# Zero-padded keys for the score products of a chunked recurrence, in a fused kernel of recurrence and two MLPs

## The chip, the cores and the metric

One Trainium2 chip, one of its cores. The metric is the device time of one execution in microseconds (us), lower is better. All data is float32; the MLP products run in the form of float32 that the profile calls fp32r, each value split into a rounded part and a rest.

## The reference

A gated linear recurrence over 768 tokens for 4 batches and 8 heads of 48 channels, then two MLPs on the 3072 tokens.

```python
for t in range(S):
    kt, vt, rt = (k[:, :, t], v[:, :, t], r[:, :, t])
    cur = np.einsum('bhd,bhe->bhde', u[None] * kt, vt)
    y[:, :, t] = np.einsum('bhd,bhde->bhe', rt, state + cur)
    state = w[None, :, :, None] * state + np.einsum('bhd,bhe->bhde', kt, vt)
...
x = attn_out, as (3072 tokens, 384)
h = x @ w_in;  x = (h * np.tanh(np.log1p(np.exp(h)))) @ w_out      # 384 -> 2048 -> 384
h = np.maximum(x @ w_in2, 0.0);  out = (h * h) @ w_out2            # 384 -> 2048 -> 384
```

## The kernel before

**Tiles.** The 768 tokens are cut into 6 tiles of 128 (index j). In a tile each of the 4 batches (b) has 4 pairs of heads (p), so a tile has 16 units (u = 4b + p), and unit n = 16j + u counts them over the whole program: 96 in all. MLP work on a tile is on its 512 tokens (4 batches of 128), in 16 slices f of the hidden width, which go in groups of 4.

**A unit.** The keys and the receptances of a pair lie by channel: head 0 in partitions 0 to 47, head 1 in 64 to 111, zeros between and behind. `make_hats` (L816) on VectorE scales them by powers of the decay, for a whole batch at once (`rt`, `kt`, 128x512). Then, on TensorE:
- `unit_first` (L1133) makes the scores of both heads, `unit_scores` (L1118): one matmul for each head, with 48 rows of the array each, head 0 into bank `a_ps` and head 1 into bank `b_ps`; and the outer product for the state, `unit_outer` (L1131), into `a_ps` behind the scores.
- VectorE multiplies each head's scores with a 128x128 mask into `at_sb` (`mask_scores`, L856, two operations a unit), and adds the outer product to the state (`update_state`, L868, two operations).
- `unit_last` (L1140) multiplies the receptances by the old state (L1156) and the masked scores by the values (L1161) into `y_ps`.

A product of two plain float32 operands is two passes on the array, each with a weight load of its own: a matmul of the code is two MATMUL and two LDWEIGHTS rows in the trace (a transpose is one).

**Order.** Each engine's program is written out by hand. In tile 0 the units run alone, with filler products that keep TensorE running (`idle_products`). The units 16 to 23 go among the first MLP slices. From unit 24 on there is a fixed pattern, a group: four `up_step`s of MLP 1 (nine 512-column matmuls each, L1179 to L1181), transposes of a batch that is ready (L1094), then four times `unit_first`, `down_step` (nine 512-column matmuls, L1192 and L1196), `unit_last`: one batch for each group. Batch (5, 3) ends the units, at about 472 us; the second half is MLP alone. The last 8 units have no outer product (`keeps_state`).

**Buffers.** `a_ps` and `b_ps` serve every unit: scores of unit n may be written when unit n-1 is masked (`pe.wait_ge(masked, n)`, L1114), and the outer products alternate between two column ranges of `a_ps`. `unit_last` of unit n waits for its mask, one `down_step` behind its `unit_first`. In a group VectorE runs: two masks, an update, the hats of the next batch, a mask, an update, four `gated` (L888), a mask, an update, the row sums of the next batch (`diag_sum`, L829), an update, `take_y` (L839), four `rest_g` (L896).

Of the kernel before, what the change touches and what calls it, by code (L numbers as in the profile page):

```python
# [8 lines left out]
ALU = mybir.AluOpType  # L9
# [5 lines left out]
P = 128  # L15
BATCH, HEADS, SEQ, HD = 4, 8, 768, 48
DM, DF = HEADS * HD, 2048
CHUNK = 128
TILES = SEQ // CHUNK
TOK = BATCH * CHUNK  # L20
PAIRS = HEADS // 2
HPAD = 64
# [31 lines left out]
def build(nc, loads, w_rows, u_rows, natural, weights1, weights2, out, stepped):  # L54
    with ExitStack() as ctx:
# [46 lines left out]

        zeros = at_sb[:, 0, 1, :]

        room = x2_sb[:, :, :, :].rearrange("p a b c -> p (a b c)")

        def carve(start, *shape):
# [77 lines left out]
        def loaded(j, b):  # L185

            if isinstance(j, int) and j == 0 and b >= 2:
                return first_loads[b - 2]
            return ring[:, b % 2, :]
# [10 lines left out]

        def banks(j, u):

            b, p = divmod(u, PAIRS)
            first, second, y = a_ps, b_ps, y_ps
            if isinstance(j, int) and j == 0:
                if u % 2 == 0:  # L210
                    first, second = acc[0], acc[1]
                if b % 2:
                    y = acc[2]
            kv0 = CHUNK + 2 * HD * (u % 2)
            kv = first[:, kv0:kv0 + 2 * HD]
            if isinstance(j, int) and j == 0:
                kv = h_ps[u % 2][:, 0:2 * HD]
            return [first[:, 0:CHUNK], second[:, 0:CHUNK]], kv, y
# [33 lines left out]
        def keeps_state(j, u):  # L252
            return not last_tile(j) or u < AHEAD
# [500 lines left out]
        def _(dve):  # L754
# [58 lines left out]
                dve.wait_ge(down, FT * (TILES - 1) + f + 1)  # L813
                nc.vector.tensor_copy(w_sb[:, 0, f, :], w2_stage[:, s * WCOLS:(s + 1) * WCOLS]).then_inc(w_round, 1)  # L814

            def make_hats(j, b):  # L816
                wait_loaded(dve, j, b)
                rt = loaded(j, b)[:, RT0:RT0 + PAIRS * CHUNK].rearrange("p (a t) -> p a t", a=PAIRS)
                kt = loaded(j, b)[:, KT0:KT0 + PAIRS * CHUNK].rearrange("p (a t) -> p a t", a=PAIRS)
                nc.vector.tensor_tensor(rt, rt, pw_sb[:, :, 0:CHUNK], ALU.mult)  # L820
                nc.vector.tensor_tensor(kt, kt, pi_sb[:, :, :], ALU.mult).then_inc(hats, 1)

            def diag_sum(j, b):
                n = BATCH * j + b
# [7 lines left out]
            def take_y(j, b):  # L832
                n = BATCH * j + b
                dve.wait_ge(av, PAIRS * (n + 1))
                dve.wait_ge(dv, n + 1)
                if not is_start(n):

                    dve.wait_ge(y_t, n)
                nc.vector.tensor_tensor(y_sb[:, :], banks(j, b * PAIRS)[2][:, 0:DM], dv_sb[:, :],  # L839
                                        ALU.add).then_inc(y_done, 1)  # L840
# [8 lines left out]
            def mask_scores(j, u):  # L849
                n = UNITS * j + u  # L850
                dve.wait_ge(unit, n + 1)
                if not (isinstance(n, int) and n < 2):

                    dve.wait_ge(av, n - 1)
                for i in range(2):
                    op = nc.vector.tensor_tensor(at_sb[:, u % 2, i, :], banks(j, u)[0][i], mask[:, :], ALU.mult)  # L856
                op.then_inc(masked, 1)
# [89 lines left out]
                    rest_x(0, b - 1)  # L947
            mask_scores(1, 0)
            take_y(0, BATCH - 1)
            rest_x(0, BATCH - 1)  # L950
            dve.wait_ge(state, 2 * UNITS)
            for u in range(1, 6):
# [24 lines left out]
            def first_tile_group():  # L977

                rest_x(1, 1)
                mask_scores(1, 8)  # L980
                mask_scores(1, 9)
                update_state(1, 8)
                make_hats(1, 3)
                gated(0, 4)
                gated(0, 5)
                mask_scores(1, 10)
                update_state(1, 9)
                gated(0, 6)
                gated(0, 7)
                rest_g(0, 4)  # L990
                rest_g(0, 5)
                mask_scores(1, 11)
                update_state(1, 10)
                rest_g(0, 6)
                rest_g(0, 7)
                diag_sum(1, 3)
                update_state(1, 11)
                take_y(1, 2)

            def mlp1_tile(j):  # L1000
                for i in range(GROUPS):

                    if is_start(j) and i == 0:
                        first_tile_group()
                        continue
                    now, passed = batch_at(j, i)
                    tile, group = (j, i + 1) if i < GROUPS - 1 else (j + 1, 0)
                    following = batch_after(*now) if now and not (last_tile(now[0]) and now[1] == BATCH - 1) else None
                    units = [(now[0], PAIRS * now[1] + p) for p in range(PAIRS)] if now else None
                    if passed:  # L1010
                        rest_x(*passed)
                    if now:
                        mask_scores(*units[0])
                        mask_scores(*units[1])
                        if keeps_state(*units[0]):
                            update_state(*units[0])
                    if following:
                        make_hats(*following)
                    if now:
                        mask_scores(*units[2])  # L1020
                        if keeps_state(*units[1]):
                            update_state(*units[1])
                    for k in range(2 * i, min(2 * i + 2, KT)) if last_tile(j) else ():
                        round_x2(TILES, k, 0)
                        rest_x2(TILES, k, 0)
                    if last_tile(j) and tile is j and i:
                        for m in range(GROUP):
                            round_w2(GROUP * (i - 1) + m)
                    for f in range(GROUP * group, GROUP * (group + 1)):
                        if last_tile(j) and tile is not j:  # L1030
                            squared(tile, f)
                            round_w2(GROUP * (i - 1) + f)
                        else:
                            gated(tile, f)
                    if now:
                        mask_scores(*units[3])
                        if keeps_state(*units[2]):
                            update_state(*units[2])
                    if following:
                        diag_sum(*following)  # L1040
                    if now:
                        if keeps_state(*units[3]):
                            update_state(*units[3])
                        take_y(*now)
                    if not (last_tile(j) and tile is not j):
                        for f in range(GROUP * group, GROUP * (group + 1)):
                            rest_g(tile, f)
# [25 lines left out]
        def _(pe):  # L1073
# [20 lines left out]
                    op = nc.tensor.transpose(y_parts(j, b)[:, g, :], y_sb[:, g * P:(g + 1) * P], ident[:, :])  # L1094
                op.then_inc(y_t, 1)

            def unit_scores(j, u):

                b, p = divmod(u, PAIRS)
                n = UNITS * j + u  # L1100
                scores = banks(j, u)[0]
                rt = loaded(j, b)[:, RT0 + p * CHUNK:RT0 + (p + 1) * CHUNK]
                kt = loaded(j, b)[:, KT0 + p * CHUNK:KT0 + (p + 1) * CHUNK]
                if isinstance(n, int) and n < PAIRS:
                    pe.wait_ge(hats, n + 1)
                elif p == 0:
                    pe.wait_ge(hats, BATCH * j + b + PAIRS)
                if isinstance(n, int) and n == 1:

                    pe.wait_ge(turned, 2 + PAIRS)  # L1110
                if not (isinstance(n, int) and n < 2):


                    pe.wait_ge(masked, n - 1 if isinstance(j, int) and j == 0 else n)  # L1114
                    pe.wait_ge(state, 2 * (n - 1 if keeps_state(j, u) or u == AHEAD else STATES))
                for i in range(2):
                    rows = slice(HPAD * i, HPAD * i + HD)
                    op = nc.tensor.matmul(scores[i], kt[rows, :], rt[rows, :], start=True, stop=True)  # L1118
                if isinstance(n, int) and 2 <= n < UNITS + 2:
                    idle_products(6, h_ps[u % 2][:, 2 * P:4 * P])  # L1120
                return op
# [10 lines left out]

            def unit_first(j, u):  # L1133

                op = unit_scores(j, u)
                if keeps_state(j, u):
                    op = unit_outer(j, u)
                op.then_inc(unit, 1)
# [80 lines left out]


            idle_products(6, h_ps[0][:, 2 * P:4 * P])
            unit_scores(0, 0)
            idle_products(16, h_ps[0][:, 2 * P:4 * P])
            unit_scores(0, 1)
            unit_outer(0, 0).then_inc(unit, 1)
            unit_outer(0, 1).then_inc(unit, 1)
# [147 lines left out]
```

## Time and profile before

| | us |
|---|---|
| median of 3 runs | 981.75 |
| the runs | 982.25, 964.22, 981.75 |
| the profiled execution | 961.29 |
| its span, first to last instruction | 959.4 |
| TensorE (matmul) busy | 947.5 (99%) |
| TensorE weight load busy | 780.2 (81%) |
| VectorE / ScalarE / GpSimd busy | 402.6 / 491.6 / 291.1 |

In the profile PE is a matmul on TensorE and PEld a weight load, which may lie beside a matmul; DVE is VectorE, ACT ScalarE, POOL GpSimd, SP the queue that issues the DMAs. The ends of matmuls are modelled, so durations of PE rows overlap each other; the distance between two starts is the better measure, and so are the starts of the weight loads. L1118 is line 1118 of the kernel before.

### The profile page before, as it was taken

The numbers are of one execution on the slowest core, as the hardware profiler recorded it, in microseconds if no ns is written. First come the engines' busy times: TensorE is split into PE (matmuls) and PEld (weight loads), VectorE is DVE, ScalarE is ACT, GpSimd is POOL, SyncE is SP. The second block draws the span as 40 slices with busy tenths as digits, with TensorE's granted clock in tenths as the row PEclk, the third lists the DMA queues.
The fourth block names the chain that finished last, engine by engine and source line by source line (L and its number), as shares of the span: only waits on it lengthen the run. The fifth ranks groups of instructions, "written<-read, shape, count | busy, mean of one in ns | idle before, by whom it ended". The sixth has DMA issues, their size and how long they took to land.

```text
span 959.4 us, 13534 instructions
## 1 busy us (share of the span) xinstructions
PE 947.5 (99%) x4773; PEld 780.2 (81%) x4773; DVE 402.6 (42%) x804; ACT 491.6 (51%) x849; POOL 291.1 (30%) x232
## 2 busy tenths in 40 slices
PE   8999999999999999999999999999999999999998
PEld 6778888888888888888887887888888888888887
DVE  7767655555555555554325542312213113122110
ACT  3377667666766666566688752333333233333322
POOL 6692621111111111221000637333333333333332
PEclk9999999999999999999999999999999999999999
DMA  7433111111111111110200310000000000000000
GB/s 304 167 133 109 56 51 50 50 50 50 49 49 49 50 49 49 55 70 23 79 22 0 117 49 1 1 33 0 0 33 0 0 33 0 33 0 0 33 1 33
DMA packets 9686, 46.30 MB, mean 48 GB/s; under 512 B 1200, under 2 KB 1328, under 8 KB 6704
## 3 DMA queue, kind: packets, MB, share of 16 engines
q1 hardware_dynamic: 9648, 45.82, 13.3%
q8 instruction: 21, 0.34, 0.2%
q14 instruction: 17, 0.14, 0.0%
HBM read 41.09 MB, written 4.72 MB: 48 GB/s over the span
## 4 chain that ended last, share of the span: by engine, by line
PE 93%; DVE 2%; ACT 2%; POOL 1%; issue 1%; DMA 0%; DVEq 0%; POOLq 0%; ACTq 0%
PE acc L1192 26%; PE h L1179 13%; PE h L1181 13%; PE h L1180 13%; PE acc L1196 13%; PE y_ps L1161 4%; PE a_ps L1118 4%; PE a_ps L1131 3%; PE y_ps L1156 2%; PE h L1078 1%; POOL w_sb L398 1%; PE y_ps L1094 1%; POOL g_sb L406 1%; ACT hidden L550 0%; DVE hidden L888 0%
## 5 line engine op out<-in xcount | busy, mean ns | idle before, releaser
L1192 PE MATMUL acc<-g_sb,w_sb 128*128 128x512 f32 x1152 | 300.9, 396 | 0.9 <-ACT g_sb L524 0.9
L1192 PEld LDWEIGHTS acc<-g_sb,w_sb 128*128 128x128 f32 x1152 | 211.0, 188 | 42.8 <-ACT g_sb L524 1.1
L1179 PE MATMUL h<-x_sb,w_sb 128*128 (+1 forms) x576 | 228.6, 397 | 0.6 <-ACT hidden L544 0.6
L1181 PE MATMUL h<-x_sb,w_sb 128*128 (+1 forms) x576 | 224.7, 390 | 0.0
L1180 PE MATMUL h<-x_sb,w_sb 128*128 (+1 forms) x576 | 224.4, 390 | 0.0
L406 POOL TENSOR_TENSOR g_sb<-hidden,g_sb 128x512 fp32r<-128x512 f32 x96 | 123.5, 1288 | 241.1 <-ACT g_sb L524 241.1
L905 DVE SCALAR_TENSOR_TENSOR hidden<-h,hidden 128x512 f32<-128x512 f32 x96 | 66.4, 692 | 293.4 <-ACT hidden L616 277.1
L616 ACT ACTIVATE hidden<-h 128x512 f32<-128x512 f32 x96 | 57.4, 598 | 252.1 <-PE h L1181 252.1
L1196 PE MATMUL acc<-g_sb,w_sb 128*128 128x512 f32 x576 | 162.9, 390 | 0.4
L524 ACT ACTIVATE g_sb<-hidden 128x512 fp32r<-128x512 f32 x192 | 117.7, 626 | 69.1 <-PE acc L1196 44.2
L1196 PEld LDWEIGHTS acc<-g_sb,w_sb 128*128 128x128 f32 x576 | 107.8, 188 | 24.7 <-POOL g_sb L406 1.8
L1181 PEld LDWEIGHTS h<-x_sb,w_sb 128*128 128x128 f32 x576 | 108.1, 188 | 23.1
L1179 PEld LDWEIGHTS h<-x_sb,w_sb 128*128 128x128 f32 x576 | 108.3, 188 | 22.1 <-issue 1.0
L1180 PEld LDWEIGHTS h<-x_sb,w_sb 128*128 128x128 f32 x576 | 108.3, 188 | 21.1
L543 ACT ACTIVATE hidden<-h 128x512 f32<-128x512 f32 x96 | 57.5, 599 | 100.4 <-PE h L1181 85.2
L440 POOL TENSOR_TENSOR dv_sb<-ring,du_sb 128x384 f32<-128x384 f32 x22 | 23.7, 1079 | 257.1 <-DVE y_sb L839 247.4
L856 DVE TENSOR_TENSOR at_sb<-a_ps,mask 128x128 f32<-128x128 f32 x88 | 25.6, 290 | 135.9 <-PE a_ps L1131 117.0
L888 DVE SCALAR_TENSOR_TENSOR hidden<-hidden 128x512 f32<-128x512 f32 x96 | 63.6, 721 | 37.4 <-ACT hidden L556 36.9
L896 DVE TENSOR_TENSOR g_sb<-hidden,g_sb 128x512 fp32r<-128x512 f32 x96 | 70.3, 788 | 5.2 <-ACT g_sb L524 5.1
L398 POOL TENSOR_TENSOR w_sb<-ring,w_sb 128x768 fp32r<-128x768 f32 x16 | 30.9, 1949 | 102.7 <-DVE w_sb L814 102.7
L544 ACT ACTIVATE hidden<-h 128x512 f32<-128x512 f32 x96 | 57.0, 594 | 0.0
L550 ACT ACTIVATE hidden<-hidden 128x512 f32<-128x512 f32 x96 | 52.6, 619 | 0.3
(114 smaller groups left out, 914.4 us busy)
## 6 DMA issues: line engine op xcount, KB each, us to landing
ring<-loads SPq DMA_DIRECT2D x21, 1152.0 KB, 5.0
x_sb<-weights SPq DMA_DIRECT2D x16, 384.0 KB, 6.2
ring<-weights SPq DMA_DIRECT2D x16, 384.0 KB, 3.1
out<-x_sb SPq DMA_DIRECT2D x5, 768.0 KB, 3.3
hidden<-loads SPq DMA_DIRECT2D x1, 1152.0 KB, 9.4
x_sb<-loads SPq DMA_DIRECT2D x1, 1152.0 KB, 12.0
out<-ring SPq DMA_DIRECT2D x3, 256.0 KB, 2.0
ring<-loads SPq DMA_DIRECT2D x1, 640.0 KB, 4.8
```

Source lines behind the costliest of these rows:

```text
L406: nc.gpsimd.tensor_tensor(g_sb[:, i, 1, :], c_sb[:, i, :], g_sb[:, i, 0, :].bitcast(F32), ALU.subtract).then_inc(g_rest, 1)
L524: nc.scalar.activation(g_sb[:, i, 0, :], c_sb[:, i, :], ACT.Copy).then_inc(g_round, 1)
L543: nc.scalar.activation(c_sb[:, i, :], h_ps[f % 2][:, :], ACT.Silu)
L616: nc.scalar.activation(t_sb[:, i, :], h_ps[f % 2][:, :], ACT.Relu).then_inc(relu, 1)
L888: nc.vector.scalar_tensor_tensor(out=c_sb[:, i, :], in0=t_sb[:, i, :], scalar=ROOT_HALF, in1=c_sb[:, i, :], op0=ALU.add, op1=ALU.mult).the ...
L896: nc.vector.tensor_tensor(g_sb[:, i, 1, :], c_sb[:, i, :], g_sb[:, i, 0, :].bitcast(F32), ALU.subtract).then_inc(g_rest, 1)
L905: nc.vector.scalar_tensor_tensor(out=c_sb[:, i, :], in0=h_ps[f % 2][:, :], scalar=0.0, in1=t_sb[:, i, :], op0=ALU.max, op1=ALU.mult).then_ ...
L1179: nc.tensor.matmul(h_ps[i][:, :], wt[0], xs[0], start=k == 0, stop=False)
L1180: nc.tensor.matmul(h_ps[i][:, :], wt[0], xs[1], start=False, stop=False)
L1181: op = nc.tensor.matmul(h_ps[i][:, :], wt[1], xs[0], start=False, stop=k == KT - 1)
L1192: nc.tensor.matmul(acc[c][:, :], w_sb[:, part, f, DM + c * P:DM + (c + 1) * P], g_sb[:, i, 0, :], start=f == 0 and part == 0, stop=False)
L1196: return nc.tensor.matmul(acc[c][:, :], w_sb[:, 0, f, DM + c * P:DM + (c + 1) * P], g_sb[:, i, 1, :], start=False, stop=f == FT - 1)
```

## The change

From unit 24 on (`padded`, which is false for tile 0 and for the first 8 units of tile 1; 72 units remain) the scaled keys no longer stay in place. They are written to a buffer `kp_sb` with one plane for each head: plane i holds head i in its 64 partitions and zeros in the other 64. So the score matmul of a head takes all 112 rows (`PROWS`) of receptances, of which the other head's meet zeros. Both heads' scores go side by side into one bank, which alternates by unit between `b_ps` and `a_ps`, with the unit's outer product behind them. One mask operation of 128x256 serves both heads. `kp_sb` lies in the last slot of `x2_sb`, which is free until tile 4's output is copied there, and its zeros are set once. The hats are made in two parts: receptances at the old place, keys (two operations on 64 partitions each) later, when the batch before has issued its last scores, since there is one `kp_sb`. The waits of `unit_scores` move into `unit_ready`, and the scores of unit n now wait for the mask of unit n-2.

```diff
+        kp_sb = x2_flat[:, (X2SLOTS - 1) * KT * TOK:(X2SLOTS - 1) * KT * TOK + 2 * PAIRS * CHUNK]
+        kp_sb = kp_sb.rearrange("p (i a t) -> p i a t", i=2, a=PAIRS)
...
+        def padded(j, u):
+            return not (isinstance(j, int) and UNITS * j + u < UNITS + AHEAD)
...
             b, p = divmod(u, PAIRS)
+            if padded(j, u):
+                both = (b_ps, a_ps)[u % 2]
+                return ([both[:, i * CHUNK:(i + 1) * CHUNK] for i in range(2)],
+                        both[:, 2 * CHUNK:2 * CHUNK + 2 * HD], y_ps)
...
+            def make_k_hats(j, b):
                 kt = loaded(j, b)[:, KT0:KT0 + PAIRS * CHUNK].rearrange("p (a t) -> p a t", a=PAIRS)
-                nc.vector.tensor_tensor(kt, kt, pi_sb[:, :, :], ALU.mult).then_inc(hats, 1)
+                if not padded(j, b * PAIRS):
+                    nc.vector.tensor_tensor(kt, kt, pi_sb[:, :, :], ALU.mult).then_inc(hats, 1)
+                    return
+                dve.wait_ge(unit, PAIRS * (BATCH * j + b))
+                for i in range(2):
+                    rows = slice(HPAD * i, HPAD * (i + 1))
+                    op = nc.vector.tensor_tensor(kp_sb[rows, i, :, :], kt[rows, :, :], pi_sb[rows, :, :], ALU.mult)
+                op.then_inc(hats, 1)
...
+                if padded(j, u):
+                    both = (b_ps, a_ps)[u % 2][:, 0:2 * CHUNK].rearrange("p (i t) -> p i t", i=2)
+                    nc.vector.tensor_tensor(at_sb[:, u % 2, :, :], both,
+                                            mask[:, :].unsqueeze(1).broadcast_to([P, 2, CHUNK]),
+                                            ALU.mult).then_inc(masked, 1)
+                    return
...
             take_y(0, BATCH - 1)
+            nc.vector.memset(kp_sb[HPAD:P, 0, :, :], 0.0)
+            nc.vector.memset(kp_sb[0:HPAD, 1, :, :], 0.0)
             rest_x(0, BATCH - 1)
...
-                    pe.wait_ge(masked, n - 1 if isinstance(j, int) and j == 0 else n)
+                    two_banks = isinstance(n, int) and UNITS <= n <= UNITS + AHEAD
+                    pe.wait_ge(masked, n if two_banks else n - 1)
...
                 for i in range(2):
+                    if padded(j, u):
+                        op = nc.tensor.matmul(scores[i], kp_sb[0:PROWS, i, p, :], rt[0:PROWS, :],
+                                              start=True, stop=True, skip_group_check=True)
+                        continue
                     rows = slice(HPAD * i, HPAD * i + HD)
                     op = nc.tensor.matmul(scores[i], kt[rows, :], rt[rows, :], start=True, stop=True)
```

On TensorE, a middle unit of a batch in the loop over the tiles, before (a row's `128x128` is its output; names in front of the arrow are written, behind it read):

```order
L1118 MATMUL a_ps<-ring 128x128
L1118 MATMUL b_ps<-ring 128x128
L1131 MATMUL a_ps<-ring 112x96
L1192 MATMUL acc<-g_sb,w_sb 128x512 x6
L1196 MATMUL acc<-g_sb,w_sb 128x512 x3
```

and in the changed kernel, where L1158 is the score matmul, L1175 the outer product, L1237 and L1241 the `down_step`, and `x_sb` stands for `kp_sb`, whose place in memory goes by an alias:

```order
L1158 MATMUL b_ps<-ring,x_sb 128x128 x2
L1175 MATMUL b_ps<-ring 112x96
L1237 MATMUL acc<-g_sb,w_sb 128x512 x6
L1241 MATMUL acc<-g_sb,w_sb 128x512 x3
```

The order stays; the two score matmuls now write the same bank and read the padded keys.

On VectorE, the end of a group in the same loop, from the fourth mask on, before:

```order
L856 TENSOR_TENSOR at_sb<-a_ps,mask 128x128
L856 TENSOR_TENSOR at_sb<-b_ps,mask 128x128
L868 SCALAR_TENSOR_TENSOR st_sb<-st_sb,pw_sb,a_ps 48x48 x2
L825 ISA
L829 TENSOR_REDUCE du_sb<-dq_sb 128x8
L868 SCALAR_TENSOR_TENSOR st_sb<-st_sb,pw_sb,a_ps 48x48 x2
L834 REGISTER_ALU
L839 TENSOR_TENSOR y_sb<-y_ps,dv_sb 128x384
L896 TENSOR_TENSOR g_sb<-hidden,g_sb 128x512 x4
```

and in the changed kernel:

```order
L881 TENSOR_TENSOR at_sb<-a_ps,mask 128x256
L898 SCALAR_TENSOR_TENSOR st_sb<-st_sb,pw_sb,b_ps 48x48 x2
L837 ISA
L840 TENSOR_TENSOR x_sb<-ring,pi_sb 64x512 x2
L849 REGISTER_ALU
L853 TENSOR_REDUCE du_sb<-dq_sb 128x8
L898 SCALAR_TENSOR_TENSOR st_sb<-st_sb,pw_sb,a_ps 48x48 x2
L858 REGISTER_ALU
L863 TENSOR_TENSOR y_sb<-y_ps,dv_sb 128x384
L926 TENSOR_TENSOR g_sb<-hidden,g_sb 128x512 x4
```

Two masks became one, and the two operations that scale the keys (L840) moved here from behind the receptances' (which stay at their place, between the first update and the third mask); `take_y` and `rest_g` follow as before.

## Rows read from the trace of the kernel before

**Rows 1.** The page: busy time, share of span, instructions; granted clock in 40 slices.
```profile
PE 947.5 (99%) x4773; PEld 780.2 (81%) x4773; DVE 402.6 (42%) x804; ACT 491.6 (51%) x849; POOL 291.1 (30%) x232
...
PEclk9999999999999999999999999999999999999999
```
**Rows 2.** Busy time by stretch: from:to, length, each engine busy (instructions), clock, DMA.
```profile
77.50:477.50 400.00, 400.00 (x2177) 329.70 (x2177) 216.90 (x505) 260.01 (x428) 83.81 (x73) 1.00 0.15 52
477.50:959.40 481.90, 477.87 (x2103) 393.86 (x2101) 128.12 (x174) 192.99 (x338) 154.18 (x112) 1.00 0.06 21
```
**Rows 3.** Timeline, weight loads, inside a group: start, length, instruction, xcount.
```profile
326.98 0.53 PEld L1161 LDWEIGHTS y_ps<-ring,at_sb 128*128 128x128 f32 x4
327.56 0.18 PEld L1118 LDWEIGHTS a_ps<-ring 48*128 48x128 f32 x1
...
327.67 0.19 PEld L1118 LDWEIGHTS a_ps<-ring 48*128 48x128 f32 x1
...
327.98 0.27 PEld L1131 LDWEIGHTS a_ps<-ring 128*112 128x112 f32 x2
328.17 0.54 PEld L1192 LDWEIGHTS acc<-g_sb,w_sb 128*128 128x128 f32 x3
```
**Rows 4.** Timeline, first unit of a group, behind the last up_step; the group before begins at 301.50.
```profile
301.50 0.37 PE L1118 MATMUL a_ps<-ring 48*128 48x128 f32 x1
...
323.76 0.39 PE L1181 MATMUL h<-x_sb,w_sb 128*128 x1
324.08 0.18 PEld L1118 LDWEIGHTS a_ps<-ring 48*128 48x128 f32 x1 [0.35 <-issue]
...
324.69 0.19 PEld L1192 LDWEIGHTS acc<-g_sb,w_sb 128*128 128x128 f32 x1
```
**Rows 5.** Timeline, transposes between two up_steps.
```profile
319.33 0.49 PEld L1094 LDWEIGHTS y_ps<-ident,y_sb 128*128 128x128 f32 x3
319.56 0.50 PE L1094 MATMUL y_ps<-ident,y_sb 128*128 128x128 f32 x3
319.78 0.19 PEld L1179 LDWEIGHTS h<-x_sb,w_sb 128*128 128x128 f32 x1
319.81 0.47 PE L1179 MATMUL h<-x_sb,w_sb 128*128 x1
...
320.12 0.40 PE L1180 MATMUL h<-x_sb,w_sb 128*128 x1
320.12 0.19 PEld L1181 LDWEIGHTS h<-x_sb,w_sb 128*128 128x128 f32 x1
```
**Rows 6.** Timeline, weight loads of a unit_last behind a down_step.
```profile
330.14 0.42 PEld L1156 LDWEIGHTS y_ps<-st_sb,ring 112*128 112x128 f32 x2
330.47 0.53 PEld L1161 LDWEIGHTS y_ps<-ring,at_sb 128*128 128x128 f32 x4
```
**Rows 7.** Timeline of VectorE, the end of a group.
```profile
335.46 0.29 DVE L856 TENSOR_TENSOR at_sb<-a_ps,mask 128x128 f32<-128x128 f32 x1
335.67 0.28 DVE L856 TENSOR_TENSOR at_sb<-b_ps,mask 128x128 f32<-128x128 f32 x1
335.87 0.55 DVE L868 SCALAR_TENSOR_TENSOR st_sb<-st_sb,pw_sb,a_ps 48x48 f32<-48x48 f32 x2
336.45 0.55 DVE L829 TENSOR_REDUCE du_sb<-dq_sb 128x8 f32<-128x384 f32 x1
338.15 0.56 DVE L868 SCALAR_TENSOR_TENSOR st_sb<-st_sb,pw_sb,a_ps 48x48 f32<-48x48 f32 x2 [1.15 <-PE y_ps L1161]
338.74 0.56 DVE L839 TENSOR_TENSOR y_sb<-y_ps,dv_sb 128x384 f32<-128x384 f32 x1
339.21 3.12 DVE L896 TENSOR_TENSOR g_sb<-hidden,g_sb 128x512 fp32r<-128x512 f32 x4
```
**Rows 8.** Timeline of VectorE, scaling of the keys in the same group.
```profile
330.05 0.68 DVE L821 TENSOR_TENSOR ring<-ring,pi_sb 128x512 f32<-128x512 f32 x1
331.95 0.29 DVE L856 TENSOR_TENSOR at_sb<-a_ps,mask 128x128 f32<-128x128 f32 x1 [1.21 <-PE a_ps L1131]
```
**Rows 9.** Timeline, the same operation beside one of GpSimd.
```profile
103.90 2.28 POOL L398 TENSOR_TENSOR w_sb<-x_sb,w_sb 128x768 fp32r<-128x768 f32 x1
...
104.41 2.31 DVE L821 TENSOR_TENSOR ring<-ring,pi_sb 128x512 f32<-128x512 f32 x1
```
**Rows 10.** Timelines of ScalarE and TensorE, the group's follow-on: gates, transposes, third up_step.
```profile
340.37 0.60 ACT L543 ACTIVATE hidden<-h 128x512 f32<-128x512 f32 x1 [0.67 <-PE h L1181]
340.87 0.59 ACT L544 ACTIVATE hidden<-h 128x512 f32<-128x512 f32 x1
...
342.14 0.49 PE L1094 MATMUL y_ps<-ident,y_sb 128*128 128x128 f32 x3
342.38 0.48 PE L1179 MATMUL h<-x_sb,w_sb 128*128 x1
```
**Rows 11.** Timeline of VectorE: where the two memsets go, and a memset of 128 columns.
```profile
1.09 0.17 DVE L758 MEMSET at_sb<- 128x128 f32 x1
...
44.18 0.56 DVE L839 TENSOR_TENSOR y_sb<-acc,dv_sb 128x384 f32<-128x384 f32 x1
45.90 0.56 DVE L845 TENSOR_TENSOR x_sb<-acc,x_sb 128x384 fp32r<-128x384 f32 x1 [1.16 <-ACT x_sb L514]
```

More of the change, by code:

```diff
@@ L814, in round_w2, with make_r_hats, make_hats @@
                 nc.vector.tensor_copy(w_sb[:, 0, f, :], w2_stage[:, s * WCOLS:(s + 1) * WCOLS]).then_inc(w_round, 1)
-            def make_hats(j, b):
+            def make_r_hats(j, b):
                 wait_loaded(dve, j, b)
                 rt = loaded(j, b)[:, RT0:RT0 + PAIRS * CHUNK].rearrange("p (a t) -> p a t", a=PAIRS)
+                nc.vector.tensor_tensor(rt, rt, pw_sb[:, :, 0:CHUNK], ALU.mult)
+            def make_k_hats(j, b):
                 kt = loaded(j, b)[:, KT0:KT0 + PAIRS * CHUNK].rearrange("p (a t) -> p a t", a=PAIRS)
-                nc.vector.tensor_tensor(rt, rt, pw_sb[:, :, 0:CHUNK], ALU.mult)
-                nc.vector.tensor_tensor(kt, kt, pi_sb[:, :, :], ALU.mult).then_inc(hats, 1)
+                if not padded(j, b * PAIRS):
[6 more added lines that the diff above has]
+                op.then_inc(hats, 1)
+            def make_hats(j, b):
+                make_r_hats(j, b)
+                make_k_hats(j, b)
             def diag_sum(j, b):
@@ L982, in first_tile_group @@
                 update_state(1, 8)
-                make_hats(1, 3)
+                make_r_hats(1, 3)
                 gated(0, 4)
@@ L993, in first_tile_group @@
                 update_state(1, 10)
+                make_k_hats(1, 3)
                 rest_g(0, 6)
@@ L1017, in mlp1_tile @@
                     if following:
-                        make_hats(*following)
+                        make_r_hats(*following)
                     if now:
@@ L1039, in mlp1_tile @@
                     if following:
+                        make_k_hats(*following)
                         diag_sum(*following)
@@ L1095, in transposes, with unit_ready @@
                 op.then_inc(y_t, 1)
-            def unit_scores(j, u):
+            def unit_ready(j, u):
                 b, p = divmod(u, PAIRS)
                 n = UNITS * j + u
-                scores = banks(j, u)[0]
-                rt = loaded(j, b)[:, RT0 + p * CHUNK:RT0 + (p + 1) * CHUNK]
-                kt = loaded(j, b)[:, KT0 + p * CHUNK:KT0 + (p + 1) * CHUNK]
                 if isinstance(n, int) and n < PAIRS:
@@ L1111, in unit_scores @@
                 if not (isinstance(n, int) and n < 2):
-                    pe.wait_ge(masked, n - 1 if isinstance(j, int) and j == 0 else n)
+                    two_banks = isinstance(n, int) and UNITS <= n <= UNITS + AHEAD
+                    pe.wait_ge(masked, n if two_banks else n - 1)
                     pe.wait_ge(state, 2 * (n - 1 if keeps_state(j, u) or u == AHEAD else STATES))
+            def unit_scores(j, u):
+                b, p = divmod(u, PAIRS)
+                n = UNITS * j + u
+                scores = banks(j, u)[0]
+                rt = loaded(j, b)[:, RT0 + p * CHUNK:RT0 + (p + 1) * CHUNK]
+                kt = loaded(j, b)[:, KT0 + p * CHUNK:KT0 + (p + 1) * CHUNK]
                 for i in range(2):
+                    if padded(j, u):
+                        op = nc.tensor.matmul(scores[i], kp_sb[0:PROWS, i, p, :], rt[0:PROWS, :],
+                                              start=True, stop=True, skip_group_check=True)
+                        continue
                     rows = slice(HPAD * i, HPAD * i + HD)
@@ L1133, in unit_first @@
             def unit_first(j, u):
+                unit_ready(j, u)
                 op = unit_scores(j, u)
@@ L1221, in _ @@
             idle_products(6, h_ps[0][:, 2 * P:4 * P])
+            unit_ready(0, 0)
             unit_scores(0, 0)
             idle_products(16, h_ps[0][:, 2 * P:4 * P])
+            unit_ready(0, 1)
             unit_scores(0, 1)
```

## The prediction

> **What bounds the kernel now.** I read the page first: TensorE is busy for 99% of the span at the full granted clock, with its weight loads at 81% and no other engine above ACT's 492 of 959 us [rows 1]. The busy time by stretch places this. From 77.5 to 477.5 us, which holds all 72 units that the change touches, PE is busy 400.00 of 400.00 us; behind it, in MLP work alone, 477.87 of 481.90 us [rows 2]. The clock is 1.00 in both, so nothing is to be won or lost there. In this stretch only what TensorE itself does sets the time: each 0.01 us that a unit's products take less is taken off the end, 72 times, as long as no other engine becomes late. So the third view is the timeline at the unit. Because matmul ends are modelled, I go by the starts of weight loads.
>
> **What the scores cost now.** Rows 3 show a unit in the middle of a batch. The four loads of L1161 last 0.53 us from first start to last end, one lasts 0.19 us, so they start (0.53 - 0.19) / 3 = 0.11 us apart and the last one starts at 327.32. The next load, the first of the scores, starts only at 327.56: 0.24 us where the stream had 0.11. The two heads then go side by side (the rows of head 1, left out, start 0.01 us later), the second pass 0.11 us after the first, and then the load of the outer product starts 0.31 us after that of the second pass (327.67 to 327.98), as if the array was emptied before it. The outer product's two passes take 0.19 us, and the first load of the `down_step` is at 328.17. From the last L1161 load to that one: 0.85 us. So the side-by-side form saves two passes and pays two gaps, 0.13 us in front and 0.20 us behind, at the changes between a half array and the full one.
>
> Rows 4 show the first unit of a group. In a stream the next load starts together with the matmul in front (L1181 loads at 320.12, the start of L1180's matmul [rows 5]); here that would be at 323.76, and the score load comes at 324.08. From 323.76 to the first `down_step` load, 324.69: 0.93 us.
>
> **What they cost after it.** Removed: the change of form on both sides. Added: two passes more, so four in a row. How far apart they start is the price that decides. Nearest row: transposes are float32 with 128 columns on the full array; three loads in 0.49 us, the last 0.14 long, so it starts at 319.68, and the next load is at 319.78, 0.10 us later [rows 5]. The L1161 loads give 0.11 [rows 3]; those products have 48 columns, so they tell of the load, not of 128 columns of streaming. I take 0.11. The ends: 0.08 us from below, three transposes between the matmul starts 319.56 and 319.81 [rows 5]; from above, the passes don't overlap with the next load and each takes what the side-by-side pair shows from one pass to the outer product, 0.31 us, which holds an emptying too; over both passes it is (327.98 - 327.56) / 2 = 0.21 us, and this mean is the end that I take.
> - Middle of a batch: five steps of 0.11 (to the four score loads and to the outer product's), then 0.19 for the outer product as now: 0.74 us against 0.85. Saved: 0.11 us, 54 units.
> - First of a batch: the load is free at 323.76, its matmul waits 0.23 us for the 512-column one in front (the distance from there is that of rows 6: load at 330.14, whose successor starts with the matmul, and rows 5), then three more score loads and the outer product's, 0.23 + 3 x 0.11 = 0.56, and 0.19: 0.75 us against 0.93. Saved: 0.18 us, 18 units.
> - The last 8 units have no outer product; the gap of 0.20 us is then in front of the `down_step`, so the same is saved.
>
> Sum: 54 x 0.11 + 18 x 0.18 = 5.9 + 3.2 = 9.2 us.
>
> **The rest of the change costs nothing if these covers hold.** VectorE's end of a group [rows 7]: mask from 335.46, then 335.67, 335.87, row sums at 336.45, and 1.15 us idle before 338.15. One mask of 256 columns instead of two of 128: 128 columns take 0.21 us from start to start and 384 (`take_y`, 338.74 to 339.21) take 0.47, so 256 take about 0.34 against 0.41; 0.07 us gained. The keys' two operations come in behind 336.45: the same form of 512 columns took 0.68 us [rows 8], so on half the partitions I count no less, about 0.6 each from start to start: 1.2 us. 336.38 + 1.2 + 0.58 for the row sums = 338.16, where the next operation starts at 338.15 now. The idle time is used up and nothing is late. Queued behind are `take_y` (338.74), for which the transposes at 342.14 wait, and four `rest_g`, for which ScalarE's gates wait [rows 7, 10]. First `rest_g` ends about 340.0, the gate starts at 340.37 and ends 341.5, and TensorE's third `up_step`, which needs that bank, is at 342.38: 0.4 + 0.9 = 1.3 us of slack. The hats themselves are needed only by the next group's scores, 22.6 us behind this group's [rows 4], so at 346.6, 9 us later. The receptances' operation stays, the `gated` ones move 0.6 us ahead.
>
> The two memsets stand between `take_y` and `rest_x` of the last batch of tile 0. 128 columns took 0.17 us [rows 11]; four times as many, at most 0.6 each, 1.2 us, into 1.16 us idle that the wait for ScalarE's rounding leaves. Uncovered they cost the overlap at most, 0.1 us. The scores' mask wait is one unit looser, but TensorE does not wait there now: it gives nothing. No DMA or queue is moved.
>
> So the profiled execution's 961.3 us become 952.1. The median of the runs shown, 981.75, is 20 us above that execution, and the runs themselves lie 18 us apart, with nothing in the profile that says why; TensorE's passes are saved in either, so I take the 9.2 us off the median: 972.5 us.
>
> **Rivals.**
> - *A, slower: the padded passes don't overlap with the loads of their successors.* The side-by-side form loads one half of the array while nothing else stands in it; on the full array the next pass's weights go to cells that still multiply. At 0.21 us for each pass: middle 0.11 + 4 x 0.21 + 0.19 = 1.14, 0.29 more than now; first of a batch 0.23 + 4 x 0.21 + 0.19 = 1.26, 0.33 more. 54 x 0.29 + 18 x 0.33 = 21.6 us more, 1003 from the median. It decides against the change from a pass of about 0.14 us on (0.11 + 0.11 / 4). Against it: L1161, L1156 and the 512-column products all load while the one in front multiplies, on the same 128 rows [rows 3, 5, 6]. Chance 0.06.
>   The Trainium skill (TensorE: Matmul & The Clock Gate, section "The mechanism" under packing) says that a weight load overlaps with a running matmul only if it targets other row groups, and its TensorEngine Tiling (Array Packing), "Theoretical Speedup", gives up to twice the speed for two row tiles. By these the change would give that factor away, and the time would be rival A's. Rows 5 and 6 contradict the first for this kernel.
> - *B, no change: the gap in front of the scores belongs to their semaphore wait, not to the form.* Then 0.13 us stay in front, and the middle unit takes 0.87, the first (0.32 + 4 x 0.11 + 0.19) 0.95: 2 us more in all, 984. Against it: the load of L1156 waits for a semaphore too (the state, L1155) and sits in the stream, 330.14 [rows 6]. Chance 0.04. Between it and the forecast lie passes of 0.12 to 0.14 us, which leave 6 to 0 us of gain; that is the forecast's own upper end.
> - *C, slower: VectorE becomes late.* Beside a GpSimd operation the same scaling took 2.31 us [rows 9]. Two such in each group would be 2 x (2.31 - 0.60) = 3.4 us late, of which 1.3 are slack: 2.1 us of stall, 18 times, 38 us against 9 gained: 1010. It decides from 0.65 us more an operation on. GpSimd is busy 84 of 400 us in this stretch [rows 2] and starts its next work only behind `take_y`; only the groups before about 110 us, with the weights' rests, meet it. One or two of those would cost 2 to 4 us. Chance of a loss as a whole 0.03.
> - *D, faster by more: passes of 0.08 us.* 72 x 4 x 0.03 = 8.6 us more, 17.8 in all: 964. Chance 0.07; the starts of those transposes are modelled, the loads say 0.10.
>
> **How the numbers follow.** The forecast, 4 to 12 us less (passes of 0.10 to 0.125), has 0.80. The range reaches to the forecast from either of the two levels of the runs shown: 964.2 less 12 and a little of D is 949, 981.75 with B is 984; A and C lie outside. A comparison of this kernel can tell about 2%, 19 us, from no change. Faster by that needs D and more: 0.04. Slower by that is A or C: 0.08. The rest, 0.88, is within.
>
> **What would show it.** Right: score loads four in a row 0.11 us apart with no gap in front of the first or behind the last; a unit with its `down_step` shorter by 0.1 us, a group by 0.5 (22.6 to 22.1); PE still busy throughout; VectorE without idle between the row sums and the update, and `take_y` not later. Wrong: score loads 0.2 us apart (A), 0.24 us still in front of the first (B), TensorE waiting for ACT's gates or for `take_y` behind a group (C).

## The result: a saving of the kind foreseen, and a base that was wrong

| | before | changed |
|---|---|---|
| median of 20 runs, us | 964.34 | 957.69 |
| lowest and highest | 960.19, 983.81 | 953.85, 975.79 |
| span of the profiled execution | 959.4 | 959.5 |
| granted clock of that execution | 1.000 | 0.989 |
| ratio of the times | | 0.9934, 95% interval 0.9908 to 0.996 |

The change saves 0.66%, 6.4 us of 964.34 (the interval: 3.9 to 8.9). It is real, and small. The two profiled spans are equal, and that misleads. The busy time by stretch of the changed kernel's profile (columns as in [rows 2]) shows why:

```profile
35.20:55.70 20.50, 19.85 (x97) 16.15 (x96) 7.95 (x22) 3.46 (x11) 8.37 (x9) 0.50 0.12 40
...
77.50:477.50 400.00, 399.31 (x2211) 343.33 (x2212) 230.79 (x465) 264.70 (x437) 83.42 (x73) 1.00 0.16 55
477.50:959.50 482.00, 477.99 (x2104) 394.00 (x2102) 128.11 (x174) 193.17 (x339) 154.18 (x112) 1.00 0.06 21
```

For 20.5 us of tile 0, work that the change does not touch, TensorE was granted half of its clock (1.2 instead of 2.4 GHz). Six fillers in this stretch take 1.46 us instead of 0.83:

```profile
34.34 0.83 PE L1112 MATMUL h<-warm_sb 128*128 128x256 bf16 x6
...
40.71 1.46 PE L1112 MATMUL h<-warm_sb 128*128 128x256 bf16 x6
```

The runs of either kernel differ by their granted clock, and their times follow it; those with the lowest clock are left out of the ratio, but not out of the medians. The rows of before are from runs beside the experiments below:

| granted clock of the run | before, us | changed, us |
|---|---|---|
| 1.000 | 960.29, 960.42, 960.44, 961.40, 961.93 | 953.85, 953.86, 954.20 |
| 0.996 | 962.68 to 964.52 (12 runs) | 956.67, 957.45, 957.63 |
| 0.970 | 981.94, 982.05, 982.14 | 975.71, 975.79 |

By the medians of these rows the changed kernel is 6.6, 5.7 and 6.3 us faster. The clocks of the three runs shown ahead of the prediction are not on record; by their times, two (982.25 and 981.75) belong to the lowest row and one (964.22) higher up.

**The unit after it.** Weight loads of the changed kernel, a unit behind an `up_step` and one in the middle of a batch (L1158 scores, L1175 outer product, L1206 the masked scores' product, L1237 `down_step`):

```profile
326.80 0.19 PEld L1226 LDWEIGHTS h<-x_sb,w_sb 128*128 128x128 f32 x1
327.03 0.64 PEld L1158 LDWEIGHTS b_ps<-ring,x_sb 112*128 112x128 f32 x4
327.59 0.29 PEld L1175 LDWEIGHTS b_ps<-ring 128*112 128x112 f32 x2
327.80 0.30 PEld L1237 LDWEIGHTS acc<-g_sb,w_sb 128*128 128x128 f32 x2
```
```profile
330.09 0.53 PEld L1206 LDWEIGHTS y_ps<-ring,at_sb 128*128 128x128 f32 x4
330.54 0.53 PEld L1158 LDWEIGHTS a_ps<-ring,x_sb 112*128 112x128 f32 x4
330.99 0.29 PEld L1175 LDWEIGHTS a_ps<-ring 128*112 128x112 f32 x2
331.20 0.30 PEld L1237 LDWEIGHTS acc<-g_sb,w_sb 128*128 128x128 f32 x2
```

In the second the last y load starts at 330.09 + 0.53 - 0.19 = 330.43; the scores follow 0.11 us later, four of them in 0.45 us, the outer product without a gap, the `down_step` 0.21 us behind. 0.77 us from load to load, where [rows 3] have 0.85. In the first the score load starts together with the last `up_step` matmul, and the `down_step` load comes 0.77 us later; from 323.76 to 324.69 in [rows 4] it was 0.93. Taken to the nanosecond over all units that have an outer product, the medians of before and of the changed kernel are 0.858 and 0.768 us in the middle, and 0.929 and 0.773 from the last matmul of the `up_step`. 54 x 0.090 + 18 x 0.156 = 4.9 + 2.8 = 7.7 us.

Against it stand two new waits, both in the first group. One is for the first padded keys (timeline of the changed kernel):

```profile
82.89 1.38 DVE L840 TENSOR_TENSOR x_sb<-ring,pi_sb 64x512 f32<-64x512 f32 x2
...
84.33 0.38 PE L1158 MATMUL b_ps<-ring,x_sb 112*128 112x128 f32 x1
```

It makes that unit 1.185 us long instead of 0.773, 0.4 us more. The other is for `take_y` of the same group (L863, before L839), which the transposes behind it need (L1128, before L1094). Before, then changed:

```profile
92.42 0.56 DVE L839 TENSOR_TENSOR y_sb<-y_ps,dv_sb 128x384 f32<-128x384 f32 x1
...
93.43 0.40 PE L1181 MATMUL h<-x_sb,w_sb 128*128 128x512 f32 x1
93.67 0.49 PE L1094 MATMUL y_ps<-ident,y_sb 128*128 128x128 f32 x3
```
```profile
96.43 1.39 DVE L840 TENSOR_TENSOR x_sb<-ring,pi_sb 64x512 f32<-64x512 f32 x2
97.85 1.29 DVE L926 TENSOR_TENSOR g_sb<-hidden,g_sb 128x512 fp32r<-128x512 f32 x2
...
99.91 0.39 PE L1226 MATMUL h<-x_sb,w_sb 128*128 128x512 f32 x1
...
100.23 0.56 DVE L863 TENSOR_TENSOR y_sb<-y_ps,dv_sb 128x384 f32<-128x384 f32 x1
...
100.84 0.55 PE L1128 MATMUL y_ps<-ident,y_sb 128*128 128x128 f32 x3 [0.55 <-DVE y_sb L863]
```

The transposes start 0.93 us behind the last `up_step` matmul instead of 0.24: 0.7 us more. In this group VectorE worked without a pause from 82.02 us to the end of `take_y` already before, so the keys' 1.4 us found no idle time there. The view of waits (who waited for whom, in all, times, longest) has both:

```profile
PEld y_ps L1128 <- DVE y_sb L863: 1.0, 1, 1.0
...
PEld b_ps L1158 <- DVE x_sb L840: 0.6, 1, 0.6
```

Net 7.7 - 0.4 - 0.7 = 6.6 us, beside 6.4 by the ratio and 6.3 between the lowest runs (960.19 and 953.85). A regular group takes 22.19 us instead of 22.59, 0.40 less where its four units give 0.43; these 0.03 us are not explained.

**VectorE's end of a group**, which answers to [rows 7]:

```profile
338.34 0.42 DVE L881 TENSOR_TENSOR at_sb<-a_ps,mask 128x256 f32<-128x256 f32 x1
338.68 0.55 DVE L898 SCALAR_TENSOR_TENSOR st_sb<-st_sb,pw_sb,b_ps 48x48 f32<-48x48 f32 x2
339.26 1.39 DVE L840 TENSOR_TENSOR x_sb<-ring,pi_sb 64x512 f32<-64x512 f32 x2
340.68 0.55 DVE L853 TENSOR_REDUCE du_sb<-dq_sb 128x8 f32<-128x384 f32 x1
341.27 0.56 DVE L898 SCALAR_TENSOR_TENSOR st_sb<-st_sb,pw_sb,a_ps 48x48 f32<-48x48 f32 x2
341.86 0.56 DVE L863 TENSOR_TENSOR y_sb<-y_ps,dv_sb 128x384 f32<-128x384 f32 x1
342.33 3.12 DVE L926 TENSOR_TENSOR g_sb<-hidden,g_sb 128x512 fp32r<-128x512 f32 x4
```

The mask costs 0.34 us from start to start, as worked out. The keys take 1.42 us, not 1.2. The idle 1.15 us are gone and TensorE does not wait in this group.

### The profile page after: what moved, and what is told of

Its sections match the earlier page's. It is cut to its first block, busy times and chain, and to the rows that moved or that the text cites. A ratio compares the mean times of both kernels' runs of the same rounds, so it can differ in the third digit from the quotient of the medians.

```text
span 959.5 us, 13488 instructions
## 1 busy us (share of the span) xinstructions
PE 948.3 (99%) x4773; PEld 795.1 (83%) x4773; DVE 408.3 (43%) x752; ACT 491.0 (51%) x849; POOL 290.1 (30%) x232
## 4 chain that ended last, share of the span: by engine, by line
PE 91%; DVE 4%; ACT 3%; POOL 1%; issue 1%; DMA 0%; DVEq 0%; POOLq 0%; ACTq 0%
PE acc L1237 26%; PE h L1224 13%; PE acc L1241 13%; PE h L1226 13%; PE h L1225 13%; PE y_ps L1206 3%; PE a_ps L1158 2%; PE b_ps L1158 2%; PE y_ps L1201 1%; PE h L1112 1%; POOL w_sb L409 1%; PE a_ps L1175 1%; PE y_ps L1128 1%; ACT hidden L561 1%; PE a_ps L1162 1%
## 5 line engine op out<-in xcount | busy, mean ns | idle before, releaser
L1237 PE MATMUL acc<-g_sb,w_sb 128*128 128x512 f32 x1152 | 300.6, 396 | 0.0
L1237 PEld LDWEIGHTS acc<-g_sb,w_sb 128*128 128x128 f32 x1152 | 211.0, 188 | 41.0
L1226 PE MATMUL h<-x_sb,w_sb 128*128 (+1 forms) x576 | 224.7, 390 | 0.0
L1241 PE MATMUL acc<-g_sb,w_sb 128*128 128x512 f32 x576 | 163.4, 391 | 0.3
L1241 PEld LDWEIGHTS acc<-g_sb,w_sb 128*128 128x128 f32 x576 | 107.8, 188 | 24.6 <-POOL g_sb L417 1.8
L1226 PEld LDWEIGHTS h<-x_sb,w_sb 128*128 128x128 f32 x576 | 108.3, 188 | 23.0
L561 ACT ACTIVATE hidden<-hidden 128x512 f32<-128x512 f32 x96 | 52.7, 619 | 0.3
L567 ACT ACTIVATE hidden<-hidden 128x512 f32<-128x512 f32 x96 | 52.3, 615 | 0.0
```

The lines of the kernel that those rows point to most:

```text
L561: nc.scalar.activation(t_sb[:, i, :], t_sb[:, i, :], ACT.Arctan, scale=-0.5, bias=0.5).then_inc(angle, 1)
L1226: op = nc.tensor.matmul(h_ps[i][:, :], wt[1], xs[0], start=False, stop=k == KT - 1)
L1237: nc.tensor.matmul(acc[c][:, :], w_sb[:, part, f, DM + c * P:DM + (c + 1) * P], g_sb[:, i, 0, :], start=f == 0 and part == 0, stop=False)
L1241: return nc.tensor.matmul(acc[c][:, :], w_sb[:, 0, f, DM + c * P:DM + (c + 1) * P], g_sb[:, i, 1, :], start=False, stop=f == FT - 1)
```

## The experiments

Theory F: the gain is the two changes between a half and the full array that each unit no longer makes. Against it rival W (the looser mask wait and the alternating bank) and rival M (one mask operation).

**Padding alone.** The banks, the wait and the two masks of before, on the changed kernel:

```diff
-            if padded(j, u):
-                both = (b_ps, a_ps)[u % 2]
-                return ([both[:, i * CHUNK:(i + 1) * CHUNK] for i in range(2)],
-                        both[:, 2 * CHUNK:2 * CHUNK + 2 * HD], y_ps)
...
-                    two_banks = isinstance(n, int) and UNITS <= n <= UNITS + AHEAD
-                    pe.wait_ge(masked, n if two_banks else n - 1)
+                    pe.wait_ge(masked, n - 1 if isinstance(j, int) and j == 0 else n)
```

> Padded keys and their place on VectorE as in the changed kernel, but the scores go to the two banks of before, with its mask wait and two mask operations. Theory F (the gain is the two changes between a half and the full array that fall away): the four score loads follow 0.11 us apart with no gap, last y load to first down_step load 0.77 us in the middle of a batch (0.86 before), time 0.993 of before. Rival W (the gain is the looser mask wait and the alternating bank) and rival M (the gain is the single mask operation): 1.000 of before, 0.86 us.

Measured: 0.9946 (0.991 to 0.9981). Its loads (L1147 scores, L1164 outer product, L1226 `down_step`):

```profile
329.84 0.19 PEld L1195 LDWEIGHTS y_ps<-ring,at_sb 128*128 128x128 f32 x1
329.95 0.30 PEld L1147 LDWEIGHTS a_ps<-ring,x_sb 112*128 112x128 f32 x2
330.18 0.30 PEld L1147 LDWEIGHTS b_ps<-ring,x_sb 112*128 112x128 f32 x2
330.40 0.29 PEld L1164 LDWEIGHTS a_ps<-ring 128*112 128x112 f32 x2
330.61 1.24 PEld L1226 LDWEIGHTS acc<-g_sb,w_sb 128*128 128x128 f32 x6
```

The whole effect is there: 0.77 us from 329.84 to 330.61, in two banks and with two masks. The bank, the wait and the mask operation are not the gain.

**Padding undone.** The same kernel, each head's product on its own 48 rows again:

```diff
-                        op = nc.tensor.matmul(scores[i], kp_sb[0:PROWS, i, p, :], rt[0:PROWS, :],
+                        rows = slice(HPAD * i, HPAD * i + HD)
+                        op = nc.tensor.matmul(scores[i], kp_sb[rows, i, p, :], rt[rows, :],
```

> As the padding alone, but each head's matmul takes its own 48 rows of the padded buffer again, so all of the changed VectorE work stays (keys scaled late, in two operations) and only the form of the product is that of before. Theory F: 0.86 us and 1.15 us (behind an up_step) from load to load as before, time 1.000 of before, within 0.002; if the later and longer scaling of the keys costs something by itself it shows here as a time above before (the changed trace has one wait of 0.5 us for it, so at most 0.001). Rivals W and M: 1.000 too.

Measured: 1.0022 (0.9987 to 1.0056), and 0.858 us from load to load again. The view of waits has the gap in front of the score load of a batch's first unit back:

```profile
PEld a_ps L1148 <- issue: 6.0, 17, 0.4
```

So the form of the product alone is worth the difference of the two kernels, 0.9946 against 1.0022. What the later and longer scaling of the keys costs by itself lies inside this interval and stays unresolved.

**Two masks.** The changed kernel without its single mask operation (the branch of `mask_scores` for padded units is left out).

> The changed kernel with two mask operations of 128 columns for each unit instead of one of 256. Theory F: the time of the changed kernel, 0.993 of before, since VectorE has idle time left; only VectorE's two starts 0.21 us apart come back. Rival M: 1.000 of before.

Measured: 0.993 (0.9893 to 0.9966), the changed kernel's time. Rival M falls.

**One head in the half form.** In the changed kernel head 1 takes only rows 64 to 111:

```diff
-                        op = nc.tensor.matmul(scores[i], kp_sb[0:PROWS, i, p, :], rt[0:PROWS, :],
+                        rows = slice(0, PROWS) if i == 0 else slice(HPAD, PROWS)
+                        op = nc.tensor.matmul(scores[i], kp_sb[rows, i, p, :], rt[rows, :],
```

> The changed kernel, but head 1's score matmul takes only rows 64 to 111 (the zeros above are left out), behind head 0's on the full array. Theory F: the gap moves with the form: none in front of the first score load (0.11), 0.24 in front of the third, 0.31 between the fourth and the outer product's; from the last y load to the down_step about 0.11 + 0.11 + 0.24 + 0.11 + 0.31 + 0.21 = 1.09 us, 0.23 more than before in 54 units and 0.29 more in 18, 17.6 us slower, 1.018 of before. Rival B (the gap belongs to the semaphore wait on the first score load): it would not be in front of the third load, and the time would be that of before or of the changed kernel.

Measured: 1.023 (1.0152 to 1.0307). The loads, first of the whole unit, then of a narrower window with head 1's two alone:

```profile
324.87 0.53 PEld L1207 LDWEIGHTS y_ps<-ring,at_sb 128*128 128x128 f32 x4
325.32 0.72 PEld L1159 LDWEIGHTS a_ps<-ring,x_sb 112*128 112x128 f32 x4
326.16 0.27 PEld L1176 LDWEIGHTS a_ps<-ring 128*112 128x112 f32 x2
326.35 1.23 PEld L1238 LDWEIGHTS acc<-g_sb,w_sb 128*128 128x128 f32 x6
```
```profile
325.75 0.29 PEld L1159 LDWEIGHTS a_ps<-ring,x_sb 48*128 48x128 f32 x2
```

The first score load, the one that carries the semaphore wait, follows 0.11 us behind the last y load (325.21). The gap has moved with the form: head 0's second load is at 325.43, head 1's first at 325.75, 0.31 us later, and after head 1's second (325.85) another 0.31 us pass until the outer product's. Rival B, the gap as part of the semaphore wait, is refuted. From load to load 1.142 us in the middle, 0.284 more than before, and behind an `up_step` 0.218 more: 54 x 0.284 + 18 x 0.218 = 19.3 us, and about 1 for the two waits of the first group, which are here too; at equal clock (0.998) the times are 982.72 and 961.44, 21 us apart. The expected 17.6 was low mainly since the gap in front of head 1 is 0.31 and not 0.24 us: in front of the half form it is 0.24 behind a product of 48 columns, 0.31 behind one of 128 columns. (The 0.29 expected for each of the 18 units was too high.)

**More work on VectorE**, for the slack that rival C turns on: two, then four more operations of the keys' kind behind `make_k_hats`' own.

```diff
+                free = x2_flat[:, X2SLOTS * KT * TOK - PAIRS * CHUNK:X2SLOTS * KT * TOK]
+                free = free.rearrange("p (a t) -> p a t", a=PAIRS)
+                for q in range(2):
+                    part = slice(P // 2 * q, P // 2 * (q + 1))
+                    nc.vector.tensor_tensor(free[part, :, :], kt[part, :, :], pi_sb[part, :, :], ALU.mult)
```

> The changed kernel with two more operations of the keys' kind on VectorE in each group, behind the two that scale the keys (their results are not used), some 1.3 us later row sums, take_y and rest_g. The prediction's slack: 1.3 us until TensorE's third up_step waits for a gate. So at the edge: 0 to 2 us slower than the changed kernel (0.993 to 0.995 of before), groups of 22.1 us. If VectorE had no slack left (rival C): 1.3 us in each of 18 groups, 23 us more, 1.017.

> The same with four more operations, 2.7 us later. With 1.3 us of slack 1.4 us of stall in each group, 25 us more than the changed kernel, 1.019 of before, and TensorE waiting for ACT's gate at the third up_step of a group. If the slack is larger, less: nothing at 2.7 us or more.

Measured: 1.0038 (1.0004 to 1.0072) and 1.0273 (1.0237 to 1.0309). At equal clocks: two more, 963.86 and 964.06 us at 0.998, where the changed kernel had 955.34 and 955.45, 8.6 us apart; four more, 990.3 at 0.995, where the changed kernel had 956.67 to 957.63 at 0.996, 33 us. In the traces this is not spread evenly: a regular group of 22.19 us becomes 22.6 and 24.0 us long, the first one of 20.8 us 24.8 and 28.7. Two operations take 1.4 us and four 2.8, so 1.4 - 0.4 and 2.8 - 1.8 give the same slack of a regular group, 1.0 us. It was put at 1.3. The views of waits, of the first and of the second, name the place that was foreseen and `take_y` too (L868, for the transposes L1133), with two more operations in the first group alone:

```profile
PEld h L1229 <- ACT hidden L555: 4.2, 12, 0.4
PEld y_ps L1133 <- DVE y_sb L868: 2.8, 1, 2.8
```
```profile
PEld h L1229 <- ACT hidden L555: 17.2, 12, 1.5
PEld y_ps L1133 <- DVE y_sb L868: 11.8, 16, 4.1
```

**Fillers where TensorE waits in tile 0**, for the clock. It fell at different times in different profiles. In the one shown above this is at 35.2 us, behind an idle time of 1.31 us:

```profile
33.34 0.65 PE L1206 MATMUL y_ps<-hidden,at_sb 128*128 128x48 f32 x4 [1.31 <-DVE at_sb L886]
```

and in the profiles of the padding alone and of two more operations at 13.4 and 12.6 us, behind waits of 1.57 and 1.44 us ahead of the second unit's scores. Such a wait does not always bring it: the profile of before has waits of 1.24 us ahead of 18.01 and of 1.37 us ahead of 34.01 and stays at 1.000. So:

```diff
-            idle_products(16, h_ps[0][:, 2 * P:4 * P])
+            idle_products(26, h_ps[0][:, 2 * P:4 * P])
...
+                if u == 3:
+                    narrow_products(20)
                 if u:
                     unit_first(*((0, u + 1) if u < UNITS - 1 else (1, 0)))
+                if u == 10:
+                    narrow_products(20)
                 unit_last(0, u)
```

(`narrow_products` writes 128 unused columns of `y_ps`.) On the changed kernel, and on the one before:

> The changed kernel with more filler products where TensorE waits in tile 0 (26 for 16 ahead of the second unit's scores, 20 narrow ones ahead of the fifth unit's scores and of the eleventh's second half). Theory K (the runs of a kernel differ by the stretch, between about 12 and 70 us, in which the clock is granted at half, and that comes from the idle time of 1.2 us ahead of 10.6 us and others like it): granted clock 1.00 in nearly all runs, all within 2 us of 954, median 0.990 of before's. Rival L (the fall does not depend on these waits): runs spread over clocks 0.97 to 1.00 and 954 to 976 us as now, median 0.993 to 0.996.

> The kernel before with the same fillers. Theory K: clock 1.00 in nearly all runs, all within 2 us of 961.5, so the distance to the changed kernel with the fillers is 7 us with no spread to hide it. Rival L: spread from 961 to 984 us as now.

Measured: changed with fillers 955.28 median (954.43 to 956.78, 6 runs), 0.9912 (0.989 to 0.9934); before with fillers 961.41 (960.64 to 962.93, 10 runs), 0.9976 (0.996 to 0.9991). The unchanged kernel beside them had 960.44 to 982.14 in 23 runs. No run with fillers was granted less than 0.998. Busy time by stretch from 7.5 to 18 us, of before as it was and with fillers:

```profile
7.50:18.00 10.50, 8.09 (x68) 6.45 (x68) 9.78 (x20) 1.64 (x8) 6.96 (x7) 1.00 0.85 330
```
```profile
7.50:18.00 10.50, 10.30 (x102) 8.63 (x101) 9.54 (x20) 1.64 (x8) 7.26 (x7) 1.00 0.86 335
```

So the spread of 20 us within a kernel was this fall of the clock, and it goes away with TensorE's idle time in tile 0; which of the three places matters was not tried. With the spread gone the two medians compare directly: 955.28 / 961.41 = 0.9936, 6.1 us.

**Fillers, and the first padded keys earlier.** On top, `make_hats(1, 2)` goes one `rest_g` ahead on VectorE:

```diff
+            make_hats(1, 2)
             rest_g(0, 2)
-            make_hats(1, 2)
```

> The changed kernel with the fillers, and with the scaling of batch (1, 2)'s keys one operation earlier on VectorE. Theory: the fillers keep the clock, as in the run with fillers alone (955.28 median), and the only wait of TensorE for padded keys (0.53 us at the first padded unit) shrinks to nothing: 954.8 median, 0.991 of before, TensorE without a wait for L840. Rival: the wait has another end behind it (the mask of the same unit), and the time stays at 955.3.

Measured: 955.18 median (954.84 to 956.85, 6 runs), 0.9916 (0.9883 to 0.995). Its view of waits has no row for the keys any more, and the time does not show it: 955.18 and 955.28 cannot be told apart. The rival was right in kind: the wait had another end behind it, not the mask but `take_y` of the same group. With the fillers alone its row reads as in the changed kernel, here it has grown by the 0.6 us that went:

```profile
PEld y_ps L1133 <- DVE y_sb L863: 1.0, 1, 1.0
```
```profile
PEld y_ps L1133 <- DVE y_sb L863: 1.6, 1, 1.6
```

Both versions with fillers are faster than either kernel by the median, and all 12 of their runs lie within 3.0 us of the changed kernel's lowest, 953.85.

## Why the prediction was right and wrong

- **The base: wrong, and the largest miss.** "the runs themselves lie 18 us apart, with nothing in the profile that says why; TensorE's passes are saved in either, so I take the 9.2 us off the median: 972.5 us". That median, of three runs, held two whose times are those of a clock of 0.97; over 20 runs the kernel before has 964.34. So 972.5 lies above the true time of before, and the number says slower where the argument says faster. The 952.1 worked out for the profiled execution was the usable one: runs of the changed kernel at clock 1.000 took 953.9. The sentence on the clock failed with it: "The clock is 1.00 in both, so nothing is to be won or lost there" holds for the two stretches that I read, and what moved the runs lies before 77.5 us, which I did not look at. That tile 0 is full of filler products was a hint at what to look for. The measured 957.69 lies within the range of 949 to 984 since that was made to reach both levels of the runs.
- **What bounds the kernel: right.** TensorE is busy 399.31 of 400 us in the stretch, and the units' saving appears in the end but for the two waits.
- **The price of a pass: right**, 0.11 us. The gaps of 0.13 and 0.20 us are those of the change of form: the half-form head carries them with it.
- **The sum: the right terms, the outer product mis-sized.** "0.19 for the outer product as now" was taken from a pair of loads behind an emptied array. In a stream it is 0.21: the middle unit takes 0.77 us and not 0.74, the first one 0.77 and not 0.75. With the rounding of the passes (0.112 to 0.11) and of 0.858 to 0.85, the units' gain was 7.7 and not 9.2 us.
- **VectorE: the cover held in the regular groups, with less to spare, and failed in the first.** The keys' operations took 0.71 us each and not 0.60, and the slack is 1.0 and not 1.3 us. "The idle time is used up and nothing is late" was read from a regular group. In the first one there is no idle time: the first padded keys come late by 0.4 us, and `take_y` by 0.7 us for the transposes. The term "costs nothing" is 1.1 us.
- **The memsets, the mask, the looser wait: nothing, as said.** The mask operation's size was right to 0.01 us.
- **Rival A** did not occur: no padded pass takes 0.21 us. The sentence of the Trainium skill (TensorE: Matmul & The Clock Gate, "The mechanism") that a weight load overlaps a running matmul only in other row groups does not hold here: padded loads start 0.11 us apart on the same 112 rows, and in [rows 5] the load of L1181 starts at 320.12 together with the matmul of L1180 in front of it, on the same 128 rows. What it says in TensorEngine Tiling (Array Packing), "Key Properties", that a change of tiling mode drains the array, agrees with the run with one half-form head, which has 0.31 us at each change. **Rival B** is refuted by the same run (its own sum is 54 x 0.02 + 18 x 0.02 = 1.4 us and not 2). **Rival C** did not occur as it was put: no scaling of the keys took 2.3 us in the group shown or in the first. But VectorE was late in the first group without it. For a regular group its threshold is 0.71 + 1.0 / 2 = 1.2 us an operation, where I had 0.60 + 0.65 = 1.25. **D** did not occur.

## What to carry to other kernels

Before a saving of half a percent is set against a time, find out which stretch makes the runs differ, and take the time of the execution whose trace was read. Two small products side by side on half arrays can be dearer than four passes on the full one when every unit changes the form twice: price the two changes (here 0.33 us in the middle of a batch), not only the passes (0.22). Take the length of a step from a row in a stream, not from one behind a gap. A cover read in the regular part of a pattern says nothing of its first round: read that one too.

## What was not expected of the hardware

- The gap at a change from the full to the half form was longer behind the longer product: 0.24 us from load to load behind 48 columns, 0.31 behind 128. From the half to the full form it was 0.31, behind 128 columns.
- TensorE was granted 1.2 instead of 2.4 GHz in stretches in which it was busy nearly throughout (19.85 of 20.5 us in the one shown), for 3.4 us in tile 0 with one head in the half form and for 58.0 with the padding alone. Idle times of 1.2 to 1.6 us lay ahead of it, which in other executions did not bring it; with those filled no run of 22 was below 0.998 over the span.
- Fewer partitions saved VectorE nothing: 512 columns on 64 partitions took 0.71 us from start to start (1.42 for two, 339.26 to 340.68) and on 32 partitions 0.70 (2.79 for four), where the one on 128 partitions ahead of the first group took 0.60 in the kernel before (76.43 to 77.03). Each of the operations on fewer partitions starts at another partition than the one in front of it; what part of the difference that is was not tried.
